# Windowed attention and two dense networks: one transpose for two probability blocks, and the sinks' product in fp32r

### What does this kernel compute?

```python
# q, k, v: (2, 8, 768, 64); n_sink = 4, window = 128
scores = (1.0 / np.sqrt(D)) * np.matmul(q, k.transpose(0, 1, 3, 2))
rel = pos[:, None] - pos[None, :]
keep = (pos[None, :] < n_sink) | ((rel >= 0) & (rel < window))
scores = np.where(keep, scores, -1000000000.0)
a = np.exp(scores - np.max(scores, axis=-1, keepdims=True))
a = a / (np.sum(a, axis=-1, keepdims=True) + 1e-09)
x = np.matmul(a, v)                       # then (1536 tokens, 512)
# first network: w_in (512, 2048), w_out (2048, 512)
h = x @ w_in
g = np.where(h >= 1, h, np.where(h <= -1, 0.0, (h + 1) ** 2 / 4))
x = g @ w_out
# second network: w_gate, w_val (512, 1536), w_out (1536, 512)
gate = 1.0 / (1.0 + np.exp(-(x @ w_gate)))
out = (gate * (x @ w_val)) @ w_out
```

### What was edited?

For the 64 units whose query block is third or later in its sequence (`overlaid`), the mask keeps complementary triangles of the two key blocks. GpSimd adds the second block of probabilities onto the first (a new stage, `overlay`), TensorE transposes the sum once, and VectorE copies it to SBUF twice at once, times a mask of each triangle (`shares`); the two weigh products are as before. Other units are as before, with their copy on ScalarE.

The sinks' product of the second and third tile becomes one fp32r product with 96 rows in place of 16 or 32: probabilities high, low, high against values high, high, low. ScalarE writes the high parts twice (to two row groups), VectorE the low ones (`cut_sinks`, `low_sinks`). GpSimd zeroes the two new buffers before its first step. The lags of the stages are set anew.

```diff
-ALONE = dict(scores=0, neg=.5, exp=1, high_q=.1, high_k=.1, low_q=.6, low_k=.6, load=1, gather=1.9, turn_sinks=3.2, copy_sinks=3.5, weigh_sinks=4.3, turn=2.1, copy=2.5,
-             weigh=4, norm=4.6, turn_x=6.3, high_x=6.6, low_x=7.1, values=4.1, sinks=1.5)
-BESIDE = dict(scores=0, neg=0.3, exp=1.2, high_q=1.1, high_k=-1.5, low_q=0.95, low_k=1.75, load=3.6, gather=3, turn_sinks=6, copy_sinks=6.1,
-              weigh_sinks=8, turn=5.25, copy=5.3, weigh=8.3, norm=8.3, turn_x=10.5, high_x=10.8, low_x=10.7, values=10.6, sinks=9.9)
+ALONE = dict(overlay=1.4, scores=0, neg=0.2, exp=1, high_q=0.1, high_k=0.1, low_q=0.6, low_k=1.1, load=1.3, gather=1.9, turn_sinks=2.7,
+             copy_sinks=2.5, weigh_sinks=4.3, turn=2.2, copy=2.5, weigh=4, norm=5.2, turn_x=6.2, high_x=6.6, low_x=8.4, values=4, sinks=1.5)
+BESIDE = dict(scores=0, neg=0.3, exp=1.2, high_q=1.1, high_k=-1.5, low_q=0.95, low_k=1.75, load=5.2, gather=4.2, turn_sinks=5.8, copy_sinks=7.5,
+              weigh_sinks=8, turn=5, copy=5.1, weigh=8.3, norm=8.6, turn_x=10.5, high_x=10.8, low_x=10.7, values=10.6, sinks=9.9, cut_sinks=-3,
+              low_sinks=6.3, overlay=1)
...
+    def overlaid(self, u):
+        j, n = self.units[u]
+        s, hb, t, b, qbs, k0 = self.job(j)
+        return qbs[n] >= 2
...
             place(at, "neg", u)
+            if geo.overlaid(u):
+                place(at, "overlay", u)
             place(at, "exp", u)
...
                 place(at, "copy_sinks", pair)
+                if t >= 1:
+                    place(at, "cut_sinks", pair)
+                    place(at, "low_sinks", pair)
                 place(at, "weigh_sinks", pair)
...
# TensorE
                     own.wait_ge("s_exp", u + 1)
+                    if geo.overlaid(u):
+                        own.wait_ge("s_overlay", geo.laid(u))
...
-                    for c in [1] if qbs[n] == 0 else [0, 1]:
+                    for c in [1] if qbs[n] == 0 else [0] if geo.overlaid(u) else [0, 1]:
                         done = ten.transpose(bk[:, c * P:(c + 1) * P], prob[:, i, n, c * KB:c * KB + P], identity[:])
...
+                    if pair < KC:
+                        ten.matmul(o, sinkT[0:rows, pair % 2, :], vsink[0:rows, pair % KC, 0:len(places) * P], start=False,
+                                   stop=True, skip_group_check=True).then_inc(sem["s_sinks_pv"], 1)
+                    else:
+                        own.wait_ge("s_vsink_high", 2 * (pair - KC + 1))
+                        own.wait_ge("s_vsink_low", pair - KC + 1)
+                        ten.matmul(o, pcut[:, pair % 2, :], vcut[:, pair % KC, 0:len(places) * P], start=False,
+                                   stop=True, skip_group_check=True).then_inc(sem["s_sinks_pv"], 1)
...
# VectorE
+                elif kind == "copy" and geo.overlaid(at[0]):
+                    u, = at
+                    own.wait_ge("s_turned", u + 1)
+                    own.wait_ge("s_shares", 2)
+                    own.wait_ge("s_pv", u - PTN + 1)
+                    vec.tensor_tensor(probT[:, u % PTN, :].rearrange("p (n c) -> p n c", n=2),
+                                      bank[order.bank[("turn", u)]][:, 0:P].unsqueeze(1).to_broadcast([P, 2, P]), shares[:],
+                                      ALU.mult).then_inc(sem["s_probT_laid"], 1)
...
+                elif kind == "low_sinks":
+                    pair, = at
+                    rows = len(geo.sinks_of(pair)[1]) * geo.per * SINKS
+                    own.wait_ge("s_sinks_high", 2 * (pair - KC + 1))
+                    vec.tensor_tensor(pcut[ROWS:ROWS + rows, pair % 2, :],
+                                      bank[order.bank[("turn_sinks", pair)]][0:rows, 0:P],
+                                      pcut[0:rows, pair % 2, :].bitcast(F32), ALU.subtract).then_inc(sem["s_sinksT"], 1)
...
# ScalarE
-                elif kind == "copy":
+                elif kind == "copy" and not geo.overlaid(at[0]):
...
+                        for row in (2 * ROWS, 0):
+                            sca.copy(pcut[row:row + rows, pair % 2, :], turned).then_inc(sem["s_sinks_high"], 1)
...
# GpSimd
+            gps.memset(pcut[:].bitcast(F32), 0.0).then_inc(sem["s_zeroed"], 1)
+            gps.memset(vcut[:].bitcast(F32), 0.0).then_inc(sem["s_zeroed"], 1)
             for step in order.steps:
...
+                elif kind == "overlay":
+                    u, = at
+                    overlays[0] = geo.laid(u)
+                    j, n = geo.units[u]
+                    mine = prob[:, j % 2, n, :]
+                    own.wait_ge("s_exp", u + 1)
+                    own.wait_ge("s_low_q", queries[0])
+                    gps.tensor_tensor(mine[:, 0:P], mine[:, 0:P], mine[:, KB:SC], ALU.add).then_inc(sem["s_overlay"], 1)
```

More of the change, by code:

```diff
@@ L111, in sinks_of, with turned_by, laid @@
         return jobs, [self.place_of(jobs[0], n) for n in self.outside(self.job(jobs[0])[4])]
+    def overlaid(self, u):
+        j, n = self.units[u]
+        s, hb, t, b, qbs, k0 = self.job(j)
+        return qbs[n] >= 2
+    def turned_by(self, u):
+        mine = self.overlaid(u)
+        return ("s_probT_laid" if mine else "s_probT"), sum(self.overlaid(x) == mine for x in range(u + 1))
+    def laid(self, u):
+        return sum(self.overlaid(x) for x in range(u + 1))
     def cuts_of(self, j):
@@ L238, in turn_prob @@
         self.add("turn", u)
-        self.emptied[b] = ("s_probT", u + 1)
+        self.emptied[b] = self.geo.turned_by(u)
     def weigh(self, u):
@@ L498, in build @@
         sinkT = sbuf(att, "prob_sinkT", [MAXS * geo.per * SINKS, 2, P])
+        ROWS = MAXS * geo.per * SINKS
+        assert ROWS == 32
+        pcut = sbuf(att, "prob_sinkT_cut", [3 * ROWS, 2, P], F32R)
+        vcut = sbuf(att, "values_sink_cut", [3 * ROWS, KC, MAXS * P], F32R)
         probT = sbuf(att, "probT", [P, PTN, 2 * P])
@@ L505, in build @@
         kept = sbuf(att, "key_below_n_sink", [P, P])
+        shares = sbuf(att, "share_of_columns", [P, 2, P])
         bias0 = sbuf(att, "bias_first", [P, P])
@@ L530, in build @@
                      "s_low_k", "s_qk", "s_neg", "s_exp", "s_gather", "s_turned", "s_pv", "s_inverse", "s_norm",
-                     "s_probT", "s_sinks_turned", "s_sinksT", "s_sinks_pv", "s_turned_x", "d_w0", "d_w1",
+                     "s_probT", "s_probT_laid", "s_overlay", "s_shares", "s_sinks_turned", "s_sinksT", "s_sinks_high", "s_vsink_high", "s_vsink_low", "s_sinks_pv", "s_turned_x", "d_w0", "d_w1",
                      "d_w2", "s_weight_high_scalar", "s_weight_high_vector", "s_weight_low", "s_up", "s_down", "s_half", "s_square", "s_full",
@@ L630, in _ @@
                     o = bank[order.bank[("weigh", pair)]]
-                    own.wait_ge("s_probT", u + 1)
+                    own.wait_ge(*geo.turned_by(u))
                     own.wait_ge(f"d_v{pair % VALUES}", values_landed(pair))
@@ L657, in _ @@
                                                      for b in range(geo.job(jobs[0])[3] + 1)))
-                    ten.matmul(bank[order.bank[("weigh", pair)]][:, places[0] * P:(places[-1] + 1) * P],
-                               sinkT[0:rows, pair % 2, :], vsink[0:rows, pair % KC, 0:len(places) * P], start=False,
-                               stop=True, skip_group_check=True).then_inc(sem["s_sinks_pv"], 1)
+                    o = bank[order.bank[("weigh", pair)]][:, places[0] * P:(places[-1] + 1) * P]
+                    if pair < KC:
[6 more added lines that the diff above has]
+                                   stop=True, skip_group_check=True).then_inc(sem["s_sinks_pv"], 1)
                 elif kind == "turn_x":
@@ L705, in _ @@
             vec.memset(most[:, 0:1], float(SINKS)).then_inc(sem["s_small"], 1)
-            vec.memset(most[:, 4:5], float(P + 1)).then_inc(sem["s_small"], 1)
+            vec.memset(most[:, 4:5], float(P)).then_inc(sem["s_small"], 1)
             vec.memset(bias1[:, 1, 0:SINKS], -FAR).then_inc(sem["s_small"], 1)
@@ L776, in _ @@
                                     prob[:, j % 2, sinks[0]:len(qbs), SINK]).then_inc(sem["s_gather"], 1)
+                elif kind == "cut_sinks":
+                    pair, = at
+                    rows, cols = len(geo.sinks_of(pair)[1]) * geo.per * SINKS, len(geo.sinks_of(pair)[1]) * P
+                    own.wait_ge("s_vsink_high", 2 * (pair - KC + 1))
+                    vec.tensor_tensor(vcut[2 * ROWS:2 * ROWS + rows, pair % KC, 0:cols], vsink[0:rows, pair % KC, 0:cols],
+                                      vcut[0:rows, pair % KC, 0:cols].bitcast(F32),
+                                      ALU.subtract).then_inc(sem["s_vsink_low"], 1)
+                elif kind == "low_sinks":
+                    pair, = at
+                    rows = len(geo.sinks_of(pair)[1]) * geo.per * SINKS
[3 more added lines that the diff above has]
+                                      pcut[0:rows, pair % 2, :].bitcast(F32), ALU.subtract).then_inc(sem["s_sinksT"], 1)
                 elif kind == "norm":
@@ L896, in _ @@
```

(37 more changed lines are left out.)

### What does the profiler show before the change?

The page is one execution under the profiler, slowest core; times in us unless marked ns, Lnnn a source line. Parts: engine busy times, 40 slices in busy tenths (PEclk is TensorE's granted clock), DMA queues, the critical chain, the costliest instruction groups (busy, mean ns, idle before and its releaser), DMA issues.

```text
span 699.2 us, 9072 instructions
## 1 busy us (share of the span) xinstructions
PE 678.4 (97%) x3275; PEld 548.4 (78%) x3275; DVE 271.6 (39%) x554; ACT 296.0 (42%) x671; POOL 259.5 (37%) x213
## 2 busy tenths in 40 slices
PE   7997999999899998999999999999999999999998
PEld 5886878787778786878887888888888888888886
DVE  5757355545644644437455341111131111211111
ACT  5875466565644555545455451112321122321122
POOL 4775346564523354246587640002220002300021
PEclk9999999999999999999999999999999999999999
DMA  4754143253312222124454440002130002410011
GB/s 134 199 158 124 50 125 103 78 160 100 107 41 83 72 73 76 46 75 121 121 153 142 133 115 1 0 1 61 45 121 0 1 1 61 124 41 1 1 30 60
DMA packets 66844, 54.87 MB, mean 78 GB/s; under 512 B 4656, under 2 KB 54192, under 8 KB 66800
## 3 DMA queue, kind: packets, MB, share of 16 engines
q1 hardware_dynamic: 66112, 53.91, 27.0%
q10 hardware_dynamic: 688, 0.39, 0.2%
HBM read 54.81 MB, written 3.15 MB: 83 GB/s over the span
## 4 chain that ended last, share of the span: by engine, by line
PE 82%; DVE 6%; ACT 4%; DMA 3%; POOL 2%; issue 2%; DVEq 0%; ACTq 0%
PE bank L583 24%; PE bank L585 23%; PE bank L584 23%; PE bank L637 4%; PE bank L619 2%; DMA weight_stage<-in_w_in 2%; DVE half_activated L810 2%; PE bank L606 2%; PE bank L658 1%; POOL weight_low_early L1003 1%; DVE g_full L817 1%; PE bank L607 1%; POOL weight_low_late L1003 1%; DVE g_low L822 1%; ACT probT L890 1%
## 5 line engine op out<-in xcount | busy, mean ns | idle before, releaser
L1003 POOL TENSOR_TENSOR weight_low_early<-weight_stage,weight_high_early 128x512 fp32r<-128x512 f32 x122 | 162.8, 1343 | 344.6 <-ACT weight_high_early L915 342.4
L817 DVE TENSOR_TENSOR g_full<-bank,half_activated 128x512 f32<-128x512 f32 x84 | 58.0, 691 | 205.7 <-PE bank L585 193.6
L583 PE MATMUL bank<-x_high,weight_high_early 128*128 128x512 f32 x324 | 132.0, 407 | 0.6 <-POOL weight_low_early L1003 0.6
L585 PE MATMUL bank<-x_high,weight_low_early 128*128 128x512 f32 x324 | 127.2, 392 | 0.0
L584 PE MATMUL bank<-x_low,weight_high_early 128*128 128x512 f32 x324 | 126.8, 391 | 0.0
L933 ACT CAST g_high<-g_full 128x512 fp32r<-128x512 f32 x84 | 52.1, 620 | 131.4 <-DVE g_full L817 130.1
L822 DVE TENSOR_TENSOR g_low<-g_full,g_high 128x512 fp32r<-128x512 f32 x84 | 70.5, 839 | 50.0 <-ACT g_high L933 49.9
L915 ACT CAST weight_high_early<-weight_stage 128x512 fp32r<-128x512 f32 x117 | 70.8, 619 | 42.5 <-PE bank L585 18.0
L583 PE MATMUL bank<-g_high,weight_high_early 128*128 128x512 f32 x192 | 79.7, 415 | 0.0
L585 PE MATMUL bank<-g_high,weight_low_early 128*128 128x512 f32 x192 | 75.2, 392 | 0.0
L584 PE MATMUL bank<-g_low,weight_high_early 128*128 128x512 f32 x192 | 75.1, 391 | 0.0
(11 more groups left out here) (89 smaller groups left out, 1014.7 us busy)
## 6 DMA issues: line engine op xcount, KB each, us to landing
weight_stage<-in_w_mid SPq DMA_DIRECT2D x42, 256.0 KB, 2.7
weight_stage<-in_w_in SPq DMA_DIRECT2D x40, 256.0 KB, 2.9
weight_stage<-in_w_out SPq DMA_DIRECT2D x22, 256.0 KB, 2.7
weight_stage<-in_w_gate SPq DMA_DIRECT2D x18, 256.0 KB, 2.9
weight_stage<-in_w_val SPq DMA_DIRECT2D x18, 256.0 KB, 2.9
out<-out_stage SPq DMA_DIRECT2D x12, 256.0 KB, 2.1
k_raw<-in_kT SPq DMA_DIRECT2D x16, 165.0 KB, 3.1
q_raw<-in_qT SPq DMA_DIRECT2D x15, 128.0 KB, 3.1
```

The costliest lines, as they stand in the source:

```text
L583: ten.matmul(dst, lhs[0], rhs[0], start=first, stop=False)
L585: return ten.matmul(dst, lhs[1], rhs[0], start=False, stop=last)
L817: vec.tensor_tensor(gfull[:, i, :], bk[:, :], half[:, i, :], ALU.max if net == 0 else ALU.mult).then_inc(sem["s_full"], 1)
L1003: gps.tensor_tensor(slot_low[slot], wstage[:, n % STAGES, :], slot_high[slot].bitcast(F32), ALU.subtract).then_inc(sem["s_weight_low"], 1)
```

### How fast was the old version?

| what | before |
|---|---|
| median of 3 runs (lowest to highest) | 701.76 us (701.36 to 702.54) |
| the profiled execution's own time / its span | 700.99 us / 699.2 us |
| TensorE busy, share of the span | 678.4 us, 97% |
| VectorE | 271.6 us, 39% |
| ScalarE | 296.0 us, 42% |
| GpSimd | 259.5 us, 37% |
| chain that ended last: PE / DVE / ACT / DMA / POOL | 82% / 6% / 4% / 3% / 2% |
| mean granted clock of TensorE | 0.997 |

### Faster or slower?

Change in run time: +0.44%.

The changed kernel took 704.9 us (median of 20 runs, 699.6 to 713.68) against 701.51 us (700.25 to 702.99): ratio 1.0044, 95% interval 1.003 to 1.0058, so 0.44% slower. The runs of the changed kernel spread over 10 us (699.6 to 709.62), those of before over 3 us, and the longer ones have the lower mean granted clock: the profiled run (703.87 us, a span of 702.1 us) had 0.985, the one at 699.6 us had 0.995, the one at 709.62 us had 0.976.

A forecast was written before the change was run, and what follows sets the result against it. TensorE was taken to bound the kernel nearly everywhere. From 701.8 us, 11.7 of removed work less, 1.5 of new waits and 3 of first-tile loss more gave 694.6; predicted 694.5 us, range 688 to 702.

The forecast's parts named there:

- its term for the first tile: First tile, attention alone: addition between exponential and transpose on busy GpSimd, plus zeroing, loses about 3 us against 1.6 saved.
- the sign in that tile: First tile: a net loss, about 3 us lost being more than the 1.6 us of transposes saved.
- the prediction's rival: GpSimd and VectorE in order delay first-tile transposes (8 us) and later cuts or activations (6); about 704 us; slower 0.13.
- The removal: TensorE, all tiles: single transposes save 6.4 us, the later tiles' fp32r sinks' products 5.3 us; together 11.7 us.
- The waits beside the dense products: Later tiles, beside dense products: there is room and transposes come four places later; 1.5 us of new waits charged.

### Why was the prediction wrong?

**The main cause of the outcome is the first tile.** There attention runs alone, with no dense products to fill TensorE's waits. With the change in the first tile alone the kernel took 710.9 us, 9.2 us more than before; with the first tile put back and the rest of the change kept it took 698.2 us, 0.57% less than before (0.37 to 0.78%). The whole change took 704.9 us against 701.5. The two parts do not add up: 9.2 less 3.6 is 5.6 us, where 3.4 was measured, and the 9.2 rests on four runs from 707.4 to 714.4 us.

**How the first tile lost 8.5 us.** In the profile the tile's stretch ends at 54.60 us in place of 46.06. TensorE's granted clock was at half, 1.2 of 2.4 GHz, for 10.2 and 3.4 us of it, and never in the first tile before. That is 13.7 / 2 = 6.8 us. The first of these stretches began within a stop of TensorE of 1.21 us, behind a copy on VectorE that waited for a weight cast, which took 1.50 us beside a GpSimd subtraction in place of 0.42. TensorE's idle time from 13 us to the end of the tile's stretch grew from 1.06 to 3.63 us, and some 1.1 us more was idle at the start. These 3.7 us and the 6.8, less about 1.6 us of transposes saved, make 8.9 us. The Trainium skill ("TensorE: Matmul & The Clock Gate", "Terms") prices a throttled stretch at its length times the missing share of the clock; the two kernels' rows agree roughly, 77 matmuls from 29.3 to 39.6 us before and 43 after.

**The step of the prediction that failed** is its term for the first tile, "I expect to lose about 3 us", against 1.6 us of transposes saved there. In its place the profile shows about 10 us: 3.7 us more of idle time and 6.8 us of half clock. The prediction named a mechanism, the addition in order between exponential and transpose on a GpSimd already three quarters busy, and the sign in that tile, but priced the waits at full clock. It had no term for the clock, though the clock in the rows of before was 1.00 in just the stretch that was to be thinned. That the prediction's rival, at 704 us, came so near the measured time is in part luck: it charged 8 us of waits in the first tile and 6 later, where waits grew by 3.7 and 4.3 us and half clock cost 6.8 and 1.7.

**The removal was priced rightly.** A pair of transposes beside the dense products held TensorE 0.14 us, a single one holds it 0.04, which is the saving of 0.1 us each that I took; the sinks' product went from 1.05 to 0.23 us. Added up from each one's start to the next one's, without idle time, over the stretch from the first dense product to 310 us, the transposes of probabilities held TensorE some 8.9 us before and 3.8 after (5.0 less, where 4.8 was expected), the sinks' products some 7.0 and 1.7 (5.3 less, as expected).

**The waits beside the dense products were priced too low.** From the first dense product on I expected 10.1 us less TensorE work and 1.5 us of new waits, 8.6 us net; 5.6 us came (649.3 to 643.8 us). TensorE's idle time from there to 310 us went from 12.3 to 16.5 us, 4.3 us in place of the 1.5 I had charged. The waits for the normalized tokens, for example, went from 0.8 to 4.0 us. The profiled run also had one more stretch of 3.4 us at half clock there (6.8 in place of 3.4), another 1.7 us. 10.3 us less the 4.3 and the 1.7 would be 4.3 us; the other 1.3 us of the gain is not accounted for.

**What in the change brought it** was told apart by taking pieces away in the first tile. A second transpose whose result nobody reads did not help (704.1 us), so it is not that TensorE has fewer transposes to do. The old places of the stages in the list (lags) under the new work did not help (704.7 us). Taking away the copies on VectorE alone (704.8 us) or the additions on GpSimd alone (703.8 us) did not either; taking both away, with the single transposes and new lags kept, gave 699.1 us. So by the medians each of the two pieces by itself is enough; for the copies this is not quite clear of noise, as the runs without the additions fall into five from 697.9 to 702.2 us and five from 705.5 to 706.6. The new lags alone, under the old work, gave 699.6 us, yet three of their ten runs took 703.3 to 703.6 us, and the profiled one of these had 13.7 us of half clock before its first dense product, as the whole change had. The moved work thus makes a loss usual that the new lags can bring without it. Moving the five weight casts from VectorE to ScalarE gave 702.3 us, about half of the way from 704.9 to 699.1, but the waits moved to the key cuts on GpSimd.

**What stays open:** why in one execution the clock falls at such stops and in another not, and whether the stops bring it down. That they do is argued from their order in time; no run took all of them away with the rest of the change kept. In the run with the unread transposes the half clock began at 40.2 us, in the changed kernel at 29.3. Over the runs the median clock was 0.985 with the change, 0.993 with neither addition nor copy, and 0.995 to 0.997 before. The difference of 0.008 between the first two is 0.008 × 702 = 5.6 us, against 5.8 us between their medians. Between runs of other variants the clock does not explain all: at a clock near 0.99 the one with the unread transposes took about 704 us and the one with neither piece about 700.

### What carries over to other kernels?

Moving work off the busiest engine pays only where that engine keeps being fed. In a stage without other work to fill its waits, ask what stands in order between producer and consumer on the engines that take the work over, and whether their operations hold each other up. Where the bottleneck is TensorE at full clock, put the clock into the sum as a term of its own: here, in the first tile's profile, 3.7 us of added waits in stops of up to 1.2 us came with half-clock stretches that cost 6.8 us. Cut the profile at stage boundaries and price each stage by itself: the same change won 3.6 us with the first tile left as it was and lost 9.2 with that tile alone changed.

### What was not expected of the hardware?

A VectorE operation can be held up until a GpSimd memset of 96x2048 fp32 (1.80 us) is over: in the run with the first tile put back, a scalar operation from SBUF to SBUF that took 0.27 us before ran 2.76 us, through a GpSimd subtraction and two memsets, and ended 0.09 us after the last. In the profile of the changed kernel the same operation took 0.77 us and ended before the large memset began, so it went one way in one profile and the other way in the other, though both kernels begin alike. There the copy of the second bias (0.22 us before) ran 0.84 us beside that memset, while a subtraction with two SBUF inputs ran beside it in 0.42 us, as it did before with nothing on GpSimd beside it.

In the first tile of the changed kernel TensorE's clock stayed at half for 10.2 us, while the engine was busy 9.99 of 10.30 us by the profile; in other runs such stretches lasted 3.4, 6.8 and, with the first tile's change alone, 17.1 us. The changed kernel, on one core, had a spread of 10 us between executions (699.6 to 709.62), where the kernel before had 3 us.
